# The second product of the filter in a convolution kernel: two matmuls on 64 rows each instead of one with a block diagonal matrix

### What is the reference?

```
h_filt = (maximum(pos_emb @ w1, 0) @ w2) * window      # (12480, 64) -> (12480, 128)
u = x * v                                              # (2, 12480, 128)
y = irfft(rfft(u, 2*S) * rfft(h_filt, 2*S))[:, :S]     # along the sequence, S = 12480
x2 = (x * y).reshape(24960, 128)
h = x2 @ w_in                                          # 128 -> 2048
out = (maximum(h, 0) + alpha * minimum(h, 0)) @ w_out  # 2048 -> 128
```

### What does the change do?

Each matmul with the block diagonal matrix becomes two matmuls, one on partitions 0 to 63 and one on 64 to 127, each with 128 columns of `w2`. `w2d` is now two copies of `w2` one above the other and needs no zeros. The two halves write to different PSUM banks: both parts of a tile now use the two banks of slot 2 of `a_ps`, part 0 the first 128 values of each 256 and part 1 the second, and `h_ps` is gone. Part 1 waits for the window of part 0 of the same tile, and part 0 for the window of part 1 of the tile before. The host lays the positions out so that each half's two columns stand where the window finds them.

```diff
-            w2d = sb(c, "w2d", [128, 2, D])
+            w2d = sb(c, "w2d", [128, D])
...
-                h_ps = pb(c1, "h_ps", [128, 512])
...
-            sp.dma_start(w2d[0:FO, 0, :], w2).then_inc(w2_loaded, 16)
-            sp.dma_start(w2d[FO:128, 1, :], w2).then_inc(w2_loaded, 16)
+            sp.dma_start(w2d[0:FO, :], w2).then_inc(w2_loaded, 16)
+            sp.dma_start(w2d[FO:128, :], w2).then_inc(w2_loaded, 16)
...
-            pool.memset(w2d[:, :, :], 0.0).then_inc(zeroed, 1)
...
             def filter_back(m, part):
 
-                ps = h_ps[0:ROWS, :] if part == 0 else a_ps[0:ROWS, 2, 0:2, :].rearrange("a g n -> a (g n)")
                 pe.wait_ge(relu_done, m + 1)
-                if m:
-                    pe.wait_ge(hwin_done, 2 * m - 1 + part)
+                if m or part:
+                    pe.wait_ge(hwin_done, 2 * m + part)
                 for i in range(2):
                     at = (2 * part + i) * ROWS
-                    mm = pe.matmul(ps[:, i * 256:(i + 1) * 256], rb[:, m % 2, at:at + ROWS],
-                                   w2d[:, :, :].rearrange("o f d -> o (f d)"), start=True, stop=True)
+                    for o in range(2):
+                        half = slice(o * FO, (o + 1) * FO)
+                        mm = pe.matmul(a_ps[0:ROWS, 2, 2 * o + i, part * D:(part + 1) * D], rb[half, m % 2, at:at + ROWS],
+                                       w2d[half, :], start=True, stop=True)
                 mm.then_inc(h_ready, 1)
...
             def filter_window(m, part):
-                ps = h_ps[0:ROWS, :] if part == 0 else a_ps[0:ROWS, 2, 0:2, :].rearrange("a g n -> a (g n)")
                 dve.wait_ge(h_ready, 2 * m + part + 1)
...
-                    h_sb[:, :, spot], ps.rearrange("a (n d) -> a d n", n=n), wina[:, 0:1],
+                    h_sb[:, :, spot], a_ps[0:ROWS, 2, :, part * D:(part + 1) * D].rearrange("a n d -> a d n"), wina[:, 0:1],
                     winb[:, spot].unsqueeze(1).broadcast_to([ROWS, D, n]), ALU.mult, ALU.mult).then_inc(hwin_done, 1)
```

More of the change, by code:

```diff
@@ L98, in build @@
             table_sb = sb(c, "table_sb", [128, 8])
-            rest = sb(c, "rest", [128, 7 * AE - D * N2 - 128 - 2 * D - N2 - 16 - 6 * PW])
+            rest = sb(c, "rest", [128, 7 * AE - D * N2 - 128 - D - N2 - 16 - 6 * PW])
             h_sb = sb(c, "h_sb", [ROWS, D, N2])
@@ L305, in _ @@
             load_pos(0)
-            sp.wait_ge(zeroed, 2)
+            sp.wait_ge(zeroed, 1)
             sp.dma_start(w1d[0:FO, 0:FO], w1).then_inc(w1_loaded, 16)
             sp.dma_start(w1d[FO:128, FO:128], w1).then_inc(w1_loaded, 16)
-            sp.dma_start(w2d[0:FO, 0, :], w2).then_inc(w2_loaded, 16)
-            sp.dma_start(w2d[FO:128, 1, :], w2).then_inc(w2_loaded, 16)
+            sp.dma_start(w2d[0:FO, :], w2).then_inc(w2_loaded, 16)
+            sp.dma_start(w2d[FO:128, :], w2).then_inc(w2_loaded, 16)
             load_pos(1)
@@ L898 @@
     pos[:S] = pos_emb
-    posT = pos.reshape(ROWS, TILES, TOK // 2, 2, FO).transpose(1, 3, 4, 2, 0).reshape(TILES, 128, PW)
+    posT = pos.reshape(ROWS, TILES, 2, 2, 2, FO).transpose(1, 3, 5, 2, 4, 0).reshape(TILES, 128, PW)
     N = N1 * N2
```

### What does the profiler show before the change?

How to read it: one execution, slowest core, us unless ns; L and a number is a source line. 1 busy time by engine, 2 the same in 40 slices (tenths; PEclk the granted TensorE clock), 3 DMA queues, 4 the chain that set the end, 5 groups by cost and what they waited for, 6 DMA issues and landing times.

```text
span 1693.5 us, 26688 instructions
## 1 busy us (share of the span) xinstructions
PE 1651.2 (98%) x9370; PEld 1586.5 (94%) x9370; DVE 1340.7 (79%) x2124; ACT 1191.4 (70%) x2265; POOL 483.8 (29%) x263
## 2 busy tenths in 40 slices
PE   8999899999879999999999999999999999999998
PEld 6899788878779999999999999999999999999998
DVE  4655798989858888888878887888788878887886
ACT  2333576777657777777777777777777777777776
POOL 0000000000024444444444443444344434443443
PEclk9999999999979999999999999999999999999999
DMA  6678769996621111211121112111211121112100
GB/s 188 209 240 244 243 182 302 285 301 196 173 68 57 44 44 47 66 45 44 44 63 44 44 44 68 45 44 44 62 45 44 45 65 49 44 44 60 46 20 15
DMA packets 158945, 167.61 MB, mean 99 GB/s; under 512 B 10592, under 2 KB 136956, under 8 KB 158812
## 3 DMA queue, kind: packets, MB, share of 16 engines
q1 hardware_dynamic: 158812, 165.90, 33.1%
HBM read 115.07 MB, written 50.79 MB: 98 GB/s over the span
## 4 chain that ended last, share of the span: by engine, by line
PE 93%; DMA 2%; DVE 2%; issue 1%; ACT 1%; SPq 0%; POOL 0%; POOLq 0%; ACTq 0%; DVEq 0%
PE f_ps L576 11%; PE f_ps L578 11%; PE o_ps L588 11%; PE o_ps L590 11%; PE f_ps L577 10%; PE o_ps L589 10%; PE a_ps L500 6%; PE b_ps L546 4%; PE x_ps L521 3%; PE y_ps L567 3%; PE y_ps L566 3%; PE x_ps L522 3%; PE x_ps L523 3%; DMA bd<-Bs 1%; PE h_ps L484 1%
## 5 line engine op out<-in xcount | busy, mean ns | idle before, releaser
L839 DVE SCALAR_TENSOR_TENSOR gf<-ng,oma,f_ps 128x390 f32<-128x390 f32 x1024 | 611.7, 619 | 160.8 <-ACT ng L688 153.0
L464 POOL TENSOR_TENSOR gl<-gf,gh 128x780 fp32r<-128x780 f32 x256 | 482.5, 1885 | 875.0 <-ACT gh L692 875.0
L688 ACT ACTIVATE ng<-f_ps 128x390 f32<-128x390 f32 x1024 | 502.0, 491 | 204.9 <-PE f_ps L578 190.2
L692 ACT ACTIVATE gh<-gf 128x780 fp32r<-128x780 f32 x512 | 438.7, 857 | 71.3 <-DVE gf L839 66.7
L576 PE MATMUL f_ps<-zh,wa 128*128 128x390 f32 x1024 | 355.0, 347 | 1.9 <-DVE zl L829 1.9
L588 PE MATMUL o_ps<-gh,wa 128*128 128x390 f32 x1024 | 349.2, 341 | 2.1 <-POOL gl L464 2.1
L578 PE MATMUL f_ps<-zh,wa 128*128 128x390 f32 x1024 | 348.5, 340 | 0.0
L590 PE MATMUL o_ps<-gh,wa 128*128 128x390 f32 x1024 | 348.1, 340 | 0.0
L577 PE MATMUL f_ps<-zl,wa 128*128 128x390 f32 x1024 | 347.1, 339 | 0.0
L589 PE MATMUL o_ps<-gl,wa 128*128 128x390 f32 x1024 | 346.8, 339 | 0.0
L844 DVE TENSOR_TENSOR gl<-gf,gh 128x780 fp32r<-128x780 f32 x256 | 248.9, 972 | 67.0 <-ACT gh L692 59.2
(11 more groups left out here) (60 smaller groups left out, 1862.0 us busy)
## 6 DMA issues: line engine op xcount, KB each, us to landing
xvb<-in_xv SPq DMA_DIRECT2D x64, 392.0 KB
fm<-dft SPq DMA_DIRECT2D x91, 256.0 KB, 3.5
bd<-Bs SPq DMA_DIRECT2D x91, 256.0 KB, 3.6
pq<-bd SPq DMA_DIRECT2D x124, 182.0 KB
spill<-sp_sb SPq DMA_DIRECT2D x72, 192.0 KB, 4.4
A<-spill SPq DMA_DIRECT2D x36, 384.0 KB, 5.1
xgb<-in_xg SPq DMA_DIRECT2D x64, 195.0 KB, 3.0
out<-ob SPq DMA_DIRECT2D x64, 195.0 KB, 2.1
```

What stands on the lines that cost most here:

```text
L464: pool.tensor_tensor(gl[:, p % GP, :, 0:W], gf[p % FP][:, :, 0:W], gh[:, p % GP, :, 0:W].bitcast(F32), ALU.subtract).then_inc(gl_pool, 1)
L688: act.activation(ng[:, q % NR, 0:W], f_ps[:, q % FR, 0:W], ACT.Relu, scale=-1.0).then_inc(ng_ready, 1)
L692: act.activation(gh[:, p % GP, :, 0:W], gf[p % FP][:, :, 0:W], ACT.Copy).then_inc(gh_ready, 1)
L839: dve.scalar_tensor_tensor(gf[p % FP][:, q % 2, 0:W], ng[:, q % NR, 0:W], oma[:, j:j + 1], f_ps[:, q % FR, 0:W], ALU.mult, ALU.add).then_i ...
```

### What were the times without the change?

| what | value |
|---|---|
| median time, three executions | 1692.65 us |
| the profiled execution's own time | 1695.27 us |
| its span | 1693.5 us |
| TensorE busy, of the span | 1651.2 us (98%) |
| VectorE, ScalarE busy | 1340.7 us (79%), 1191.4 us (70%) |
| TensorE share of the chain that ended last | 93% |
| filter's second product, into `h_ps` | 64 matmul instructions, 17.4 us busy |
| filter's second product, into `a_ps` | 64 matmul instructions, 17.3 us busy |

### What did the forecast say?

TensorE sets the pace: fourteen tiles add 1.3, 2.8 or 7.3 us, the last 0.75, 0.9 or 1.2, the first may return 1; sum +1, +3 or +8. Forecast 1697.0 us, between partial overlap and none, range 1692.8 to 1702.5.

### Did it help?

The kernel needs nearly the same time, 0.41% more.

The kernel became slower. The median is 1701.82 us (1698.72 to 1705.3, seven executions) against 1693.38 us (1689.41 to 1696.39) for the kernel before beside it. The ratio is 1.0041 with a 95% interval of 1.0029 to 1.0054, which on 1693.4 us is 4.9 to 9.1 us.

A forecast was written before the change was run, and what follows sets the result against it.

The forecast's parts named there:

- The step that said where TensorE starts again: In each filter tile, TensorE can begin part 1 only 1.73 us after the transform's end, when part 0's window is done.
- The hand-over to TensorE: Between the end of part 0's window and TensorE's part 1 in each tile: 0.04 us.
- The step on the overlap of the halves: Part 1's eight 128-column instructions take 0.43 us always together, about 0.54 if only neighbours overlap, 0.86 one after another.
- the restart from idle: TensorE's restart at part 1 of each tile, after waiting for the window: 0.28 us.
- The sum: Tile period: 1.73 + 0.28 + part 1 + 1.25, with 0.04 for the hand-over: 3.73, 3.84 or 4.16 us, against 3.64.
- the forecast's 3.84 for partial and 4.16 for no overlap: Tile periods in us with part 1 at 0.54 (only neighbours on different halves overlap) or 0.86 (one after another).
- The last tile: The filter's last tile, which has no hidden product, loses about 0.75, 0.9 or 1.2 us.
- the forecast's gain of 1 us: The filter's first tile, still bound by TensorE at its slow start, may give 1 us back.

### Why the forecast of a slower kernel held, and which of its sizes did not

**The main cause of the measured outcome is a wait.** To let the two halves write to two PSUM banks at once, the change puts both parts of a tile into the same two banks, so the second part has to wait until VectorE has read the first. That reading stands behind ScalarE's and VectorE's copies of the previous transform. So three steps of other engines came into the path of every tile. Its period went from 3.64 to 4.01 us, and over the whole kernel the ratio was 1.0041 (1.0029 to 1.0054). With the halves kept and the second part moved to other banks, the period fell to 3.54 us and the kernel measured as the one before (ratio 0.9997, 0.9984 to 1.001). With the old block diagonal matmuls and nothing new but the wait, the period was 4.20 us and the ratio 1.0057 (1.0042 to 1.0072).

The wait is there although the two parts write different columns, because they share banks. The Trainium skill, page "PSUM — Partial Sum Buffer", section "PSUM bank collisions raise a hardware error", says that two engines must be kept apart by bank and partition quadrant, not by address. No run here lets them meet, so that isn't shown.

**The step that said where TensorE starts again was right.** The prediction took 1.73 us from the transform's end to the end of the first window. Measured were 1.73 us (65.83 to 67.56 in the changed kernel). The hand-over to TensorE was put at 0.04 us and is 0.14, also with block diagonal matmuls and the same wait.

**The step on the overlap of the halves was too cautious.** The prediction had 0.43 us for the second part if both halves always run together, 0.54 if only neighbours overlap and 0.86 without overlap, and leaned to something between the last two. Measured, two instructions end every 0.11 us, which is 0.43 to 0.44 us for eight, and 0.68 us with the restart from idle (0.25, put at 0.28). Taken over the whole array, the same eight instructions needed 1.09 us. The Trainium skill, page "TensorE: Matmul & The Clock Gate", section "Why this matters for your kernels", says that small matmuls on different row groups run concurrently; the trace agrees, also for f32, where one matmul of the program is two instructions.

**A cost was missing from the sum: the switch between 64 and 128 rows.** The prediction left the transform at 1.25 us. Behind the 64-row matmuls it takes 1.46, and its weights are no longer loaded ahead; behind 128-row matmuls of the same number and columns it took 1.26, with the loads ahead again. In the kernel with the halves and without the wait all four pieces of a tile show this: 0.61 us twice where the stream is 0.43, 0.86 against 0.66 for the hidden product, 1.46 against 1.25 for the transform. Together these are 0.18 + 0.18 + 0.20 + 0.21 = 0.77 us in each tile, against 2 x (0.86 - 0.43) = 0.86 us that halving the columns saves. So nine tenths of the gain went into the switches, if all that a piece takes beyond its stream is put down to them; with the number of rows alone changed, this was shown for the transform and the hidden product only. In the changed kernel only the transform's 0.21 us lies on the path, since TensorE has to wait after the first part and the hidden product anyway. The Trainium skill, page "TensorEngine Tiling (Array Packing)", section "Key Properties", says that a change of tiling mode drains TensorE; the trace agrees, with weight loads that no longer run ahead and about 0.2 us for each of the four switches.

**The sum.** The prediction added up the way to the window's end, the hand-over, the restart, the second part and the transform. With the second part at 0.43 us that gave a period of 3.73 us. Measured, the hand-over adds 0.10, the restart takes off 0.03 and the switch adds 0.21: 1.73 + 0.14 + 0.68 + 1.46 = 4.01 us. This lies between the forecast's 3.84 for partial and 4.16 for no overlap, but by luck in part: too little overlap was assumed, and the switch and most of the hand-over were left out, which partly cancel.

From the second tile to the fifteenth, the copy that follows the transform moved from 20.43 and 67.69 us to 21.82 and 73.86: 13 x 0.37 = 4.8 us more. The last tile went from 2.97 to 4.00 us, 1.0 us more where 0.75 to 1.2 had been said. In the first two tiles the forecast's gain of 1 us did not come; they ended 1.4 us later. Of that, 0.86 us lies ahead of the first part: the transform's matrix landed at 10.88 us in place of 10.02. It landed between 10.02 and 11.11 us in the five kernels, one execution of each, at 10.84 in the one that changes only the wait, and nothing shows that the change has a part in it. From there the first tile took as long as before: what its two parts saved (0.82 and 0.61 us) went into the hidden product (0.29 more) and the first transform. That transform's piece in the chain of the kernel before, of the changed kernel and of the one that changes only the wait, in this order:

```profile
15.12 1.64 PE a_ps L500 x8
...
14.86 2.75 PE a_ps L499 x8
...
14.96 1.26 PE a_ps L500 x8
```

The remaining 0.5 us fall into the second tile. TensorE starts at half of its later speed: in the changed kernel's first transform an instruction takes 0.31 us, later 0.156, which is the lower of the clock's two levels (1.2 and 2.4 GHz), though the granted clock in the profile reads 1.00 there. In the changed kernel this lasts into the second tile. In the kernel before, and in the one with the halves and without the wait, it ends within the first transform, and with the wait alone it has ended by 13.9 us, when the second part of the first tile begins. So in these executions, one of each kernel, neither the wait nor the halves alone prolong it; why it lasted longer here stays open.

By the traces the stretch ends 7.2 us later (70.66 to 77.86) and the span is 6.5 us longer. The forecast of 1697.0 us is 4.35 over the median that it started from. Of the 2.9 us by which the traces' 7.2 exceed that, about 2 lie in the first two tiles by my estimate (1.4 us lost where 0.5 to 0.9 were to be gained), the rest in the period. The measured 1701.82 us lies near the upper end of the forecast's range.

### What carries over to other kernels?

When a change splits a product over more PSUM banks, count the banks that the parts then share, and look for who still reads them: here a start of the second part held back to 1.86 us after the transform cost more than the matmuls saved. Half-array matmuls in pairs do halve the time of the stream, but each change between them and whole-array matmuls costs here as much as an instruction of some 236 columns (0.2 us, where one of 184 columns takes 0.156). A burst of eight between other products saved 0.43 us and paid 0.18 + 0.20 or 0.21. Longer runs of the same kind should be worth it by these figures; no run here has one.

### What did the runs show of the hardware that was not expected?

- Pairs of f32 matmuls on the two halves overlap fully (two instructions each 0.11 us).
- Switching between 64 and 128 rows costs about 0.2 us: 0.20 and 0.21 back to 128 rows (with the number of rows alone changed, this goes), and by what a part takes beyond its stream 0.18 to 64 rows. Behind the 64-row matmuls the weight load starts with the first matmul (both at 68.31 us), where it ran 0.21 us ahead before the change.
- On the whole array, eight instructions of 128 columns took as long as four of 256 behind the same restart, 1.09 and 1.08 us: twice the weight loads cost nothing here.
